# Folding a bias weight in other pieces and places in the start of an attention and two-layer MLP kernel

### Which function is being tuned?

```python
a2k = softmax(scale * agents @ k.T)          # 49 x 12480
agent_v = a2k @ v
x = softmax(scale * q @ agents.T) @ agent_v  # 12480 x 128
h = x @ w_in1
g = where(h >= 1, h, where(h <= -1, 0, (h + 1) ** 2 / 4))
x = g @ w_out1
h = x @ w_in2
out = (s * maximum(h, 0) ** 2 + b) @ w_out2
```

### What does the change do?

The folds of `w_out2` are five instead of four: the first halving is made in two pieces of 512 columns, one after the copy of the agents' values, one between the first two splits of `m`; the other three halvings come after the second split and not in the first step of the first chunk. TensorE spreads the two sums before the scores of query chunk 1 instead of two blocks later, folds the first values after the last block instead of before it, and makes the bias product in step 12 instead of 9. VectorE's maximum and shift for chunk 1 come after the fold factors. GpSimd's probabilities of chunk 2 come one step later (14 and 15). ScalarE gets a copy of one element ahead of its first work.

```diff
--- before.py
+++ after.py
@@ -116,6 +116,7 @@
         ident_r = sb("ident_r", [TOK, TOK], F32R)
         ones = sb("ones", [128, 128])
         gate = sb("gate", [1, 1])
+        table_gate = sb("table_gate", [1, 1])
         half = sb("half", [128, 1])
         s_b_cols = sb("s_b", [128, 2])
         bias_col = sb("bias", [128, 1])
@@ -421,9 +422,10 @@
         m_banks = [h2_ps[1], h2_ps[0], o_ps, job_ps, o_ps]
         M_STEPS = [0, 4, 8]
         KEPT = 2
+        BIAS_STEP = 12
         PROBS_STEP = 2
-        FOLDS = 4
-        assert TILES == 1 << FOLDS
+        FOLDS = 5
+        assert TILES == 1 << (FOLDS - 1)
         assert len(m_banks) == len(m_parts)
 
         def m_out(n):
@@ -590,13 +592,11 @@
                     pe.wait_ge(consts_ready, 9)
                     turn_probs(0, h1_ps[0])
                 if n == EARLY + 3:
-                    score_q(1, 1, 0)
-                if n == KV_BLOCKS - 2:
                     spread_sum(0)
                     spread_sum(1)
-                if n == KV_BLOCKS:
-                    fold_values(0)
+                    score_q(1, 1, 0)
                 weigh_v(n)
+            fold_values(0)
             keep_awake(3)
             fold_values(1)
             keep_awake(3)
@@ -927,7 +927,7 @@
                     if turns_now(i, j):
                         pe.wait_ge(y_ready, i)
                         turn_probs(i + 1, job_bank(i))
-                    if first(i) and j == scores_at(i):
+                    if first(i) and j == BIAS_STEP:
                         sum_w_out2()
 
 
@@ -978,6 +978,7 @@
                 act.dma_start(kv_ring[:, n], k[:, n * KV_COLS:(n + 1) * KV_COLS]).then_inc(k_loaded[n], 16)
 
             act.wait_ge(consts_ready, 9)
+            nc.scalar.copy(table_gate[:], ones[0:1, 0:1])
             for n in range(BLOCKS):
                 for g in range(groups_until(n - 1) if n else 0, groups_until(n)):
                     keep_scores(g)
@@ -1159,15 +1160,15 @@
                 dve.wait_ge(a_block_sum, EARLY if n == 0 else BLOCKS)
                 nc.vector.tensor_reduce(a_sum[:, n], subs(sum_by_tile(n), n_agents).rearrange("p t a -> p a t"), AX.X, ALU.add).then_inc(a_sum_ready, 1)
 
-            def fold_w_out2(n):
-
-                if n == 1:
+            def fold_w_out2(at, columns, sums):
+
+                if sums < 2:
                     dve.wait_ge(w_out2_loaded, 16)
                     dve.wait_ge(w2_split, 1)
-                at_least(dve, w_out2_folded, n - 1)
-                columns = D_FF >> n
-                stage = w_stage[0] if n == 1 else w_stage[1]
-                nc.vector.tensor_tensor(w_stage[1][:, 0:columns], stage[:, 0:columns], stage[:, columns:2 * columns],
+                at_least(dve, w_out2_folded, sums)
+                stage = w_stage[0] if sums < 2 else w_stage[1]
+                far = at + (D_FF // 2 if sums < 2 else columns)
+                nc.vector.tensor_tensor(w_stage[1][:, at:at + columns], stage[:, at:at + columns], stage[:, far:far + columns],
                                         ALU.add).then_inc(w_out2_folded, 1)
 
             dve.wait_ge(consts_ready, 9)
@@ -1208,9 +1209,6 @@
             for n in range(EARLY, BLOCKS):
                 sum_block(n)
             merge_sum(1)
-            max_q(1)
-            shift_q(1)
-
 
             dve.wait_ge(a_factor_ready, 1)
             dve.wait_ge(a_sum_spread, 1)
@@ -1229,10 +1227,12 @@
                                         halves[:].rearrange("p (t a) -> p t a", t=1).to_broadcast([ROWS, 2, n_agents]),
                                         weight[0:ROWS].rearrange("p (t a) -> p t a", t=1).to_broadcast([ROWS, 2, n_agents]),
                                         ALU.mult).then_inc(a_fold_ready, 1)
-            fold_w_out2(1)
+            max_q(1)
+            shift_q(1)
 
             dve.wait_ge(v_used, BLOCKS)
             nc.vector.tensor_copy(a_values[half_rows(0), 1], value_banks[1][half_rows(0), 0:C]).then_inc(a_values_kept[1], 1)
+            fold_w_out2(0, D_FF // 4, 0)
             dve.wait_ge(agent_v_summed, 1)
             nc.vector.tensor_copy(agent_v_t[:], h1_ps[0][:, 0:ROWS]).then_inc(agent_v_t_ready, 1)
             sum_q(1)
@@ -1243,8 +1243,11 @@
                 dve.wait_ge(m_hi_ready, n + 1)
                 nc.vector.tensor_tensor(m_lo[:, m_parts[n]], m_out(n), as_f32(m_hi[:, m_parts[n]]), ALU.subtract).then_inc(m_split, 1)
 
-            for n in range(KEPT):
-                split_m(n)
+            split_m(0)
+            fold_w_out2(D_FF // 4, D_FF // 4, 1)
+            split_m(1)
+            for n in range(2, FOLDS):
+                fold_w_out2(0, D_FF >> n, n)
 
             def split_g1(i, phase, j, lag):
                 n, place, there = item(i, phase, j, lag)
@@ -1280,9 +1283,6 @@
                     split_g1(i, phase, j, split_lags(i, j)[-1])
                     if first(i) and j in M_STEPS:
                         split_m(KEPT + M_STEPS.index(j))
-                    if first(i) and j == 0:
-                        for fold in range(2, FOLDS + 1):
-                            fold_w_out2(fold)
 
                     if first(i) and j == TILES - 1:
                         dve.wait_ge(bias_summed, 1)
@@ -1387,9 +1387,9 @@
                     n, place, there = item(i, phase, j, 0)
                     if there and sharing(n):
                         square_first(n)
-                    if step_of_scores(i, j) == 3 + first(i):
+                    if step_of_scores(i, j) == 3 + 2 * first(i):
                         round_probs(i + 2)
-                    if step_of_scores(i, j) == 4 + first(i):
+                    if step_of_scores(i, j) == 4 + 2 * first(i):
                         split_probs(i + 2)
                     n, place, there = item(i, phase, j, TILES + MLP2_DELAY)
                     if there and not after_mlp1(i):
```

### Where does the old version spend its time?

How to read it: one execution, slowest core, us unless ns; L and a number is a source line. 1 busy time by engine, 2 the same in 40 slices (tenths; PEclk the granted TensorE clock), 3 DMA queues, 4 the chain that set the end, 5 groups by cost and what they waited for, 6 DMA issues and landing times.

```text
span 1059.8 us, 25580 instructions
## 1 busy us (share of the span) xinstructions
PE 1042.1 (98%) x9330; PEld 978.0 (92%) x9330; DVE 880.9 (83%) x1465; ACT 940.7 (89%) x1748; POOL 837.1 (79%) x1222
## 2 busy tenths in 40 slices
PE   8889999999999999999999999999999999999998
PEld 7767999999999999999999999999999999999986
DVE  4689888888888888888888888888888888888876
ACT  3268999999999999999999999999999999999987
POOL 2667888888888888888888887888888888888840
PEclk9889999999999999999999999999999999999999
DMA  9700000000000000000000000000000000000000
GB/s 375 299 17 19 2 28 29 2 28 28 2 28 28 5 25 28 7 23 28 8 22 28 10 21 29 9 20 28 9 21 28 9 21 28 10 11 18 2 11 19
DMA packets 14874, 36.12 MB, mean 34 GB/s; under 512 B 1936, under 2 KB 10912, under 8 KB 14368
## 3 DMA queue, kind: packets, MB, share of 16 engines
q1 hardware_dynamic: 14032, 32.40, 8.8%
q10 hardware_dynamic: 720, 2.10, 0.5%
HBM read 23.40 MB, written 6.39 MB: 28 GB/s over the span
## 4 chain that ended last, share of the span: by engine, by line
PE 93%; DMA 3%; DVE 2%; POOL 1%; ACT 1%; SPq 0%; issue 0%; POOLq 0%
PE ps_o L769 25%; PE ps_h L724 23%; PE ps_h L700 13%; PE ps_y L744 12%; PE ps_job L744 12%; DMA sb_w_stage<-in_moe_w_out 2%; DMA sb_kv_ring<-in_v 1%; PE ps_y L667 1%; PE ps_job L667 1%; DVE sb_g_lo L1254 1%; DVE ps_h L1271 1%; PE ps_o L557 1%; PE ps_o L950 1%; PE ps_h L920 1%; PE ps_o L952 1%; PE ps_h L922 1%
## 5 line engine op out<-in xcount | busy, mean ns | idle before, releaser
L1404 POOL TENSOR_TENSOR sb_g_lo<-sb_square,sb_g_hi 128x500 fp32r<-128x500 f32 x376 | 483.0, 1284 | 31.3
L1254 DVE SCALAR_TENSOR_TENSOR sb_g_lo<-ps_h,sb_g_hi 128x500 fp32r<-128x500 f32 (+1 forms) x399 | 270.1, 677 | 75.1 <-ACT sb_g_hi L1034 63.1
L1259 DVE TENSOR_SCALAR sb_below<-ps_h 128x500 f32<-128x500 f32 (+1 forms) x376 | 253.9, 675 | 65.0 <-PE ps_h L700 61.1
L724 PE MATMUL ps_h<-sb_y_hi,sb_w_in_hi 64*128 64x500 f32 x748 | 290.4, 388 | 0.0
L769 PE MATMUL ps_o<-sb_g_hi,sb_w_out_hi 64*128 64x500 f32 x746 | 288.3, 386 | 0.8 <-ACT sb_out_ring L1063 0.8
L724 PE MATMUL ps_h<-sb_y_hi,sb_w_in_lo 64*128 64x500 f32 x748 | 287.7, 385 | 0.0
L724 PE MATMUL ps_h<-sb_y_lo,sb_w_in_hi 64*128 64x500 f32 x748 | 287.5, 384 | 0.0
L769 PE MATMUL ps_o<-sb_g_hi,sb_w_out_lo 64*128 64x500 f32 x746 | 287.3, 385 | 0.0
L769 PE MATMUL ps_o<-sb_g_lo,sb_w_out_hi 64*128 64x500 f32 x746 | 286.8, 384 | 0.0
L1271 DVE SCALAR_TENSOR_TENSOR ps_h<-sb_square,ps_h 128x500 f32<-128x500 f32 (+1 forms) x399 | 269.3, 675 | 3.2 <-POOL sb_square L1382 0.5
L1074 ACT ACTIVATE sb_square<-sb_relu 128x500 f32<-128x500 f32 (+1 forms) x400 | 248.8, 622 | 12.7
(11 more groups left out here) (175 smaller groups left out, 2605.5 us busy)
## 6 DMA issues: line engine op xcount, KB each, us to landing
sb_q_ring<-in_q SPq DMA_DIRECT2D x25, 250.0 KB, 2.9
sb_kv_ring<-in_v SPq DMA_DIRECT2D x12, 512.0 KB, 15.0
out<-sb_out_ring SPq DMA_DIRECT2D x24, 250.0 KB, 2.1
sb_probs_swap<-sb_probs_t SPq DMA_DIRECT2D x48, 95.7 KB
sb_kv_ring<-in_k SPq DMA_DIRECT2D x8, 512.0 KB, 11.6
sb_w_stage<-in_moe_w_out SPq DMA_DIRECT2D x2, 1024.0 KB, 13.2
sb_kv_ring<-in_k ACTq DMA_DIRECT2D x3, 512.0 KB, 8.8
sb_w_stage<-in_moe_w_in SPq DMA_DIRECT2D x1, 1024.0 KB, 19.1
```

What stands on the lines that cost most here:

```text
L724: mm = pe.matmul(h2_ps[place % H2_BANKS][:, 0:columns], weights, moving, start=(half == 0 and part == 0), stop=(half == 1 and part == 2), ...
L1254: nc.vector.scalar_tensor_tensor(g1_lo[:, slot, 0:columns], h1_bank(n, place), 0.0, as_f32(g1_hi[:, slot, 0:columns]), ALU.max, ALU.subtra ...
L1259: nc.vector.tensor_scalar(below[:, place % WORK_RING, 0:width(n)], h1_bank(n, place), 1.0, 1.0, ALU.min, ALU.subtract).then_inc(below_read ...
L1404: nc.gpsimd.tensor_tensor(g2_lo[:, place % SPLIT_RING, 0:columns], square, as_f32(hi), ALU.subtract).then_inc(g2_split, 1)
```

### How fast was the old version?

| | |
|---|---|
| time, median of 3 runs | 1058.08 us (1057.94 to 1059.22) |
| time of the profiled execution | 1061.85 us |
| its span | 1059.8 us |
| busy: TensorE / VectorE / ScalarE / GpSimd | 98% / 83% / 89% / 79% |
| chain that ended last, by engine | TensorE 93%, DMA 3%, VectorE 2%, GpSimd 1%, ScalarE 1% |
| granted TensorE clock, mean | 0.992 |

### What was expected?

VectorE was taken to set the pace until the two-layer pipeline is full, TensorE later. Terms 2.5 + 1.0 + 0.5 - 0.2 = 3.8 us faster gave 1054.2 us, between 1051.9 and 1056.8.

### What happened to the run time?

Run time went down by 0.55%.

| | before | after |
|---|---|---|
| time, median | 1058.01 us | 1051.69 us |
| span of the profiled execution | 1059.8 us | 1050.3 us |
| granted TensorE clock, mean of that execution | 0.992 | 0.995 |
| busy: TensorE / VectorE / ScalarE / GpSimd | 98% / 83% / 89% / 79% | 99% / 84% / 90% / 79% |

The medians are 6.3 us apart; the ratio is 0.9945, 95% interval 0.9933 to 0.9958, or 4.4 to 7.1 us faster. A second timing beside the experiments gave medians 4.3 us apart and a ratio of 0.9958 (0.9945 to 0.9970), or 3.2 to 5.8 us; both allow 4.4 to 5.8 us.

A forecast was written before the change was run, and what follows sets the result against it.

The forecast's parts named there:

- the later places: First 24 items: later bias product avoids up to 0.62 us, later probabilities up to 0.46; half of each counted, 0.5 together.
- The addition can start some 2.5 us earlier, less 0.2 for contention: Before the first addition: removing three folds saves 2.5 us; 0.2 comes off for contention with GpSimd and later splits.
- The clock then holds; 1.0 us: Behind TensorE's 2.80 us idle before its first output matmul: granted clock no longer falls to 0.60 and 0.54, 1.0 us.
- The sums' spread and the copy count as nothing: The spread of the sums and ScalarE's one-element copy: no gain counted.
- Strongest way to end slower: Moved folds stretch over GpSimd's work, holding second and third split and first addition beyond 59.9; about 1061 us; slower 0.06.

The follow-up runs named there:

- the sums' part: Kernel before with only TensorE's new value-stage order, VectorE's maximum and shift behind the fold factors, and ScalarE's one-element copy; 1057.64 us, ratio 1.0002.

### Why the prediction came out right, and short

The prediction was 1054.2 us, 3.8 us faster. Measured were 6.3 us at first and 4.3 us the second time; the first median, 1051.69, lies 0.2 us under the lower end of the range, 1051.9. The mechanism was right; the sum was short mainly by one term, the later places.

The main cause: three folds of the output weight held VectorE for 2.87 us in front of the first addition of the first MLP, and ScalarE waited 2.52 us for that addition, TensorE 2.80 us for the subtraction behind it. With the folds alone moved the kernel took 1053.99 us against 1057.43, 3.4 of the 4.8 us that the parts sum to when each is made alone (3.4 for the folds, the clock behind them included; 1.6 for the later bias product and probabilities; -0.2 for the earlier spreading of the sums).

- "The addition can start some 2.5 us earlier, less 0.2 for contention": right, 2.13 us (from 7.37 to 5.24 us behind the end of the value stage). What is missing is a fold of 128 columns that still meets GpSimd's first square. The chain of the kernel after (start, us, engine, output, line) shows it:

```profile
52.01 0.61 DVE sb_w_stage L1171
52.62 0.02 issue
52.65 0.44 DVE sb_w_stage L1171
53.08 0.02 issue
53.11 1.07 DVE sb_w_stage L1171
54.17 0.60 DVE sb_m_lo L1244
```

  512 columns took 0.61 us, 128 took 1.07: the square ran from 53.01 for a third of 3.05 us, to 54.03, and the fold ended at 54.17. The Trainium skill ("SBUF — State Buffer", section "Who interferes with whom") says that a VectorE instruction with two inputs from SBUF contends with a GpSimd instruction that reads SBUF, and that the pair of ports they share is an exclusive lock; the trace agrees, with the fold's end 0.14 us behind the square's.
- "The clock then holds; 1.0 us": right in kind, the clock being 1.00 from 60 to 68 us where it was 0.60 and 0.54. With TensorE kept busy by transposes whose result nothing uses, and the folds left in place, the first items took 1.73 us less in the trace and the kernel 0.8 us less in the median, with an interval from 1.8 us faster to 0.1 us slower. A profile shows one execution, and the low clock differs between executions. The Trainium skill ("TensorE: Matmul & The Clock Gate", section "What's actually happening") says that where the clock rises varies from run to run for one kernel. The two traces of the whole change don't differ there (0.78 from 36 to 40 us in both); over 31 executions of the kernel before the mean granted clock does vary, from 0.991 to 0.997.
- "The later bias product and probabilities, 0.5 us": this is the term that was mis-sized. Alone they made the kernel 1.6 us faster (interval 0.1 to 2.3 us), and the stretch of the first items, from the first addition to TensorE's first matmul in the later form of the work, 1.98 us shorter. The prediction took the 0.62 us that TensorE waited ahead of the bias product and the 0.46 us that VectorE waited for GpSimd, and halved both. But TensorE isn't the engine to read there. Its stop goes round through ScalarE and GpSimd and reaches VectorE as 1.00 us of idle time; the 0.46 us were lost on VectorE in full, with 0.36 us more where VectorE's own product of the probabilities met a square on GpSimd: 0.72 us long before, 0.36 after. 1.00 + 0.46 + 0.36 = 1.8 us, nearly all of the 1.98. Three lines of the kernel before, the first with the 1.00 us of idle time and what ended it, then the square and the product that began behind it:

```profile
75.67 0.68 DVE L1254 SCALAR_TENSOR_TENSOR sb_g_lo<-ps_h,sb_g_hi 128x500 fp32r<-128x500 f32 x1 [1.00 <-ACT sb_g_hi L1034]
...
81.03 1.02 POOL L1382 TENSOR_TENSOR sb_square<-sb_below 128x500 f32<-128x500 f32 x1
...
81.55 0.72 DVE L1115 TENSOR_TENSOR sb_t_probs<-sb_t_exp,sb_t_recip 126x196 f32<-126x196 f32 x1
```

  In the kernel after, the same product begins 0.01 us ahead of the square, and the square takes longer:

```profile
73.67 0.36 DVE L1116 TENSOR_TENSOR sb_t_probs<-sb_t_exp,sb_t_recip 126x196 f32<-126x196 f32 x1
...
73.68 1.23 POOL L1382 TENSOR_TENSOR sb_square<-sb_below 128x500 f32<-128x500 f32 x1
```

- "The sums' spread and the copy count as nothing": with these alone the kernel took 1057.64 us against 1057.43, from 0.7 us faster to 1.2 us slower; a gain is not shown by the timing, but the traces leave 1.0 us open (last section). The value stage ends when TensorE has weighed the last values; the factors that the sums give were ready before that, at 48.73 us against 51.51 before and at 46.80 against 48.47 after. That the two traces are 3.0 us apart at the end of this stage goes with the low clock of one execution at 40 to 50 us: three kernels with TensorE's old order, without that low clock, ended it at 48.2 to 49.7 us too.
- "Strongest way to end slower, the folds stretch over GpSimd's work again, 1061 us": it happened for one fold of three, and the split behind it began 0.7 us after its input was ready (54.10 against 53.41 us), in a place where 2.87 us had been taken away.

The sum, by the traces: 2.1 us for the start, 0.8 (median) for the clock, 1.8 for the places, 4.7 us in all; the two timings gave 6.3 and 4.3. Why the first is 1.6 us above the sum isn't shown.

### What carries over to other kernels?

Before a pipeline is full, look for the engine that sets its pace and read every wait there: 0.6 us on another engine can come back on it as 1.0 us. Work that nothing needs soon (a bias, a fold) belongs where that engine waits for something else, and where the engine that it collides with, here GpSimd, is idle. Take a stall's price at the clock from several executions, not from one profile.

### What did the runs show of the hardware that was not expected?

- Two stretches of idle TensorE of nearly the same length had different ends. The lines are the first matmul behind each, the kernel before and then after; from 28 to 36 us the clock was 1.00 in the first and 0.50, the lower level, in the second.

```profile
27.64 0.31 PE L536 MATMUL ps_job<-sb_ident,sb_a_max 128*49 128x128 f32 x1 [2.61 <-DVE sb_a_max L1131]
```

```profile
28.07 0.45 PE L538 MATMUL ps_job<-sb_ident,sb_a_max 128*49 128x128 f32 x1 [2.60 <-DVE sb_a_max L1132]
```

  The early fall was the cheap one: in the second execution TensorE then had no idle time until 43 us and no second fall at 40 us, and the value stage ended 3.0 us sooner. The fall of the kernel before at 40 us came behind a shorter idle time, 1.98 us of waiting for the values' transfer; 16 matmuls took 1.95 us there and 1.08 at 36.70 us:

```profile
40.47 1.95 PE L557 MATMUL ps_o<-sb_kv_ring,sb_a_scores 128*49 128x128 f32 x16 [1.98 <-DMA sb_kv_ring<-in_v]
```

- In the traces with the sums' part (alone, and the whole change twice) the 24 chunk steps behind the first took 1.0 us less in all than in the other five, that of the kernel before included (935.5 against 936.3 to 936.5 us from the first copy to `sb_y` to the last), about 0.13 us in every three chunks (118.14 against 118.27), although the instructions there are the same. The timings neither show nor exclude it (0.8 us between the whole change and the one without that part, but nothing for that part alone). If it holds, the sums' part isn't worth nothing, and the sum of the terms would be 5.7 us. No run looked for the cause; it stays open.
